# Half of the first layer's weight residuals are made by Pool instead of VectorE

**Profile.** The page is one execution under the profiler, slowest core; times in us unless marked ns, Lnnn a source line. Parts: engine busy times, 40 slices in busy tenths (PEclk is TensorE's granted clock), DMA queues, the critical chain, the costliest instruction groups (busy, mean ns, idle before and its releaser), DMA issues.

```text
span 2709.8 us, 50306 instructions
## 1 busy us (share of the span) xinstructions
PE 2635.2 (97%) x18410; PEld 2012.6 (74%) x18498; DVE 1229.2 (45%) x3180; ACT 1202.5 (44%) x2613; POOL 659.8 (24%) x763
## 2 busy tenths in 40 slices
PE   6999999999999999999999999999999999999998
PEld 5888886677777777777777767777777777777776
DVE  8999965444444444444444443333322333233222
ACT  3766665444444444444443443333434443344342
POOL 2576752311121111111111111111111111111112
PEclk9989999999999999999999999999999999999999
DMA  9798965966455646555442425432435454454321
GB/s 279 214 259 253 255 194 167 286 211 238 163 200 180 228 146 214 210 203 188 154 177 64 146 90 180 140 117 91 170 133 185 156 180 144 174 197 177 131 91 51
DMA packets 263383, 476.62 MB, mean 176 GB/s; under 512 B 41036, under 2 KB 179809, under 8 KB 245090
## 3 DMA queue, kind: packets, MB, share of 16 engines
q1 hardware_dynamic: 234194, 396.81, 44.7%
q0 software_dynamic: 28320, 75.94, 7.8%
q10 hardware_dynamic: 624, 0.67, 0.1%
HBM read 489.36 MB, written 137.97 MB: 232 GB/s over the span
## 4 chain that ended last, share of the span: by engine, by line
PE 86%; DVE 7%; issue 2%; POOL 2%; DMA 1%; SPq 1%; ACT 1%; POOLq 0%; DVEq 0%; ACTq 0%
PE midbank L1562 7%; PE rbank L1520 7%; PE rbank L1562 7%; PE vbank L1520 7%; PE midbank L1565 7%; PE rbank L1565 7%; PE vbank L1527 7%; PE rbank L1525 6%; PE rbank L1567 6%; PE midbank L1567 6%; PE rbank L1527 6%; PE vbank L1525 6%; PE vbank L1505 3%; POOL records L587 2%; PE rbank L909 1%
## 5 line engine op out<-in xcount | busy, mean ns | idle before, releaser
L1346 DVE SCALAR_TENSOR_TENSOR hT_low<-vbank,hT_high 128x512 bf16<-128x512 f32 (+2 forms) x472 | 274.8, 605 | 955.7 <-ACT hT_high L1461 955.3
L1324 POOL DMA_INDIRECT records<-yr,idx x199 | 200.0, 1005 | 911.6 <-DVE idx L1403 647.0
L1324 POOL DMA_INDIRECT out<-yr,idx x199 | 194.1, 975 | 915.6 <-ACT yr L1470 796.9
L1461 ACT ACTIVATE hT_high<-rbank 128x512 fp32r<-128x512 f32 (+2 forms) x472 | 250.7, 531 | 287.6 <-PE rbank L1527 285.7
L1565 PE MATMUL midbank<-down_high,hT_low 128*128 128x264 bf16 (+1 forms) x1592 | 372.5, 279 | 0.0
L1565 PE MATMUL rbank<-down_high,hT_low 128*128 128x264 bf16 (+1 forms) x1592 | 372.4, 279 | 0.0
L1461 ACT ACTIVATE hT_high<-vbank 128x512 fp32r<-128x512 f32 (+2 forms) x472 | 237.6, 529 | 301.5 <-PE vbank L1527 301.5
L1346 DVE SCALAR_TENSOR_TENSOR hT_low<-rbank,hT_high 128x512 bf16<-128x512 f32 (+2 forms) x472 | 285.1, 607 | 187.1 <-ACT hT_high L1461 182.9
L1567 PE MATMUL rbank<-down_low,hT_high 128*128 128x264 bf16 (+1 forms) x1592 | 369.1, 272 | 0.0
L1567 PE MATMUL midbank<-down_low,hT_high 128*128 128x264 bf16 (+1 forms) x1592 | 369.1, 272 | 0.0
L1520 PE MATMUL rbank<-xT_high,up_high 128*128 128x512 f32 (+2 forms) x944 | 340.3, 442 | 2.1 <-DVE hT_low L1346 2.1
(11 more groups left out here) (245 smaller groups left out, 3992.1 us busy)
## 6 DMA issues: line engine op xcount, KB each, us to landing
up_high<-w_high SPq DMA_DIRECT2D x118, 1024.0 KB
down_high<-w_high SPq DMA_DIRECT2D x59, 1056.0 KB
up_low<-w_low SPq DMA_DIRECT2D x118, 512.0 KB
down_high<-w_high SPq DMA_DIRECT2D x59, 1024.0 KB
xt<-records SPq DMA_DIRECT2D x88, 516.0 KB, 6.4
raw<-in_weights SPq DMA_DIRECT2D x128, 256.0 KB, 6.0
w_high<-high SPq DMA_DIRECT2D x128, 256.0 KB, 4.7
down_low<-w_low SPq DMA_DIRECT2D x59, 528.0 KB
```

Source lines behind the costliest of these rows:

```text
L1324: pool.indirect_dma_start(target, bass.IndirectOffsetOnAxis(idx[:, u % 4, s:s + 1], 0), yr[:, u % 3, s, lead:lead + width], None, bounds_c ...
L1346: nc.vector.scalar_tensor_tensor(hT_low[:, u % 2, f, 0:w], hbank[f % 4][:, 0:w], 0.0, hT_high[:, u % 2, f, 0:w].bitcast(f32), ALU.max, ALU ...
L1461: nc.scalar.activation(hT_high[:, u % 2, f, 0:w], hbank[f % 4][:, 0:w], ACT.Relu).then_inc(hT_high_done, 1)
```

**Timings so far.**

- time, median of 3 runs: 2711.4 us (2711.05 to 2712.42)
- the profiled execution: its time, its span: 2711.57 us, 2709.8 us
- busy: TensorE, VectorE, ScalarE, Pool: 2635.2 us (97%), 1229.2 us (45%), 1202.5 us (44%), 659.8 us (24%)
- chain that ended last, by engine: PE 86%, DVE 7%, issue 2%, POOL 2%, DMA 1%
- residuals on VectorE in the first stage (line 606): 64 of 128x512, 42.4 us, mean 683 ns
- scatters on Pool in 0 to 470 us (line 587): 186, 241.2 us, mean 1297 ns

**Reference program.**

```python
# x: (8, 3072, 256); two mixture-of-experts layers with 8 experts, D = 256, F = 1024
X = np.fft.fft(np.fft.fft(x, axis=1), axis=2).real          # rows: 8 * 3072
# layer 1: xn, en are x and expert_emb over (their row norms + 1e-6)
logits = xn @ en.T / tau
# layer 2: logits = x @ w_gate
expert_idx = np.argmax(logits, axis=1)
probs = softmax(logits)
gate_w = probs[np.arange(N), expert_idx]
for e in range(E):
    mask = expert_idx == e
    h = np.maximum(x[mask] @ w1[e], 0.0)
    out[mask] = gate_w[mask, None] * (h @ w2[e])
```

**Patch.** Pieces 4 to 7 of each batch get their residual from Pool, and a semaphore of their own, `low_pooled`; pieces 0 to 3 stay on VectorE. For batch 0 Pool makes them behind its constants. For the later batches it makes pieces 4 and 5 of the next batch ahead of a batch's scatter, and pieces 6 and 7 behind the scatter's first quarter (6 of 24 indirect DMAs). SyncE's stores wait on the new semaphore for these pieces.

```diff
--- before.py
+++ after.py
@@ -365,6 +365,7 @@
         raw_in = [sem(f"raw_in{i}") for i in range(RAWS)]
         high_done = sem("high_done")
         low_done = sem("low_done")
+        low_pooled = sem("low_pooled")
         split_stored = [sem(f"split_stored{i}") for i in range(DEPTH)]
         wg_in = sem("wg_in")
         slots_built = sem("slots_built")
@@ -419,7 +420,10 @@
                 for q in places:
                     n = 8 * b + q
                     buf = n % DEPTH
-                    sp.wait_ge(low_done, n + 1)
+                    if q < 4:
+                        sp.wait_ge(low_done, 4 * b + q + 1)
+                    else:
+                        sp.wait_ge(low_pooled, 4 * b + q - 3)
                     if q >= 4:
                         sp.sem_inc(pieces_begun, 1)
                         sp.wait_ge(w2_crossed, b * 4 + (q - 3))
@@ -576,11 +580,24 @@
             for e in range(E):
                 nc.gpsimd.memset(start_rows[:, e:e + 1], float(e * CAP)).then_inc(init_g, 1)
             build_slots(pool)
+
+            def low_part(b, q):
+
+                n = 8 * b + q
+                pool.wait_ge(high_done, n + 1)
+                nc.gpsimd.tensor_tensor(low[n % DEPTH][:], raw_of(n)[0][:], high[n % DEPTH][:].bitcast(f32), ALU.subtract).then_inc(low_pooled, 1)
+            for q in range(4, 8):
+                low_part(0, q)
             for b in range(B):
-
+                if b + 1 < B:
+                    low_part(b + 1, 4)
+                    low_part(b + 1, 5)
                 pool.wait_ge(routing, b * RT + RT)
                 pool.sem_inc(stores_begun, 1)
                 for s in range(SLOTS):
+                    if b + 1 < B and s == QUARTER:
+                        low_part(b + 1, 6)
+                        low_part(b + 1, 7)
                     if s % QUARTER == 0:
                         k = s // QUARTER
                         pool.wait_ge(mirrored, b * MB + 3 * (k + 1) + (k == 3))
@@ -652,7 +669,8 @@
                 f, g = (v.rearrange("p (k m) -> p k m", m=P) for v in (f, g))
                 add(nc.vector.tensor_tensor(f, b_[1], b_[3], ALU.subtract))
                 add(nc.vector.tensor_tensor(g, b_[1], b_[3], ALU.add))
-                low_part(batch, 4 * h)
+                if h == 0:
+                    low_part(batch, 0)
                 dve.wait_ge(butterfly, prior + 10)
                 c0, c1 = (view(tsum[:, :], i * P, [(2 * P, 3), (1, P)]) for i in range(2))
                 xb = (12 if h == 0 else 42) * P
@@ -661,7 +679,8 @@
                 for at, v, r, base in ((0, f, R2, b_[0]), (1, f, -R2, b_[0]), (3, g, R2, b_[2]), (4, g, -R2, b_[2])):
                     add(nc.vector.scalar_tensor_tensor(view(a4, ubase + at * P, [(6 * P, 3), (1, P)]), v, r, base,
                                                        ALU.mult, ALU.add))
-                low_part(batch, 4 * h + 1)
+                if h == 0:
+                    low_part(batch, 1)
                 dve.wait_ge(butterfly, prior + 16)
                 ur = arena[:, (24 if h == 0 else 30) * P:][:, 0:6 * P]
                 ud = arena[:, (30 if h == 0 else 24) * P:][:, 0:6 * P]
@@ -670,8 +689,10 @@
                     other = 3 - part
                     add(nc.vector.scalar_tensor_tensor(arena[:, at:at + 3 * P], ud[:, other * P:(other + 3) * P], sign * SIN60,
                                                        ur[:, part * P:(part + 3) * P], ALU.mult, ALU.add))
-                low_part(batch, 4 * h + 2)
-                low_part(batch, 4 * h + 3)
+                if h == 0:
+                    low_part(batch, 2)
+                if h == 0:
+                    low_part(batch, 3)
 
             def gate_low(b):
```

**Forecast.** Three loops of almost one length (VectorE, TensorE, Pool) bound the first 390 us; Pool's loop lengthens by 3.7 us in seven rounds, 26 us on 2711.4, giving 2737 us, range 2717 to 2763.

**Effect.** The kernel now needs 1.2% more time.

| | before | after |
|---|---|---|
| median time | 2711.8 us (2711.1 to 2712.4, 4 runs) | 2744.9 us (2743.3 to 2746.0, 4 runs) |
| the profiled execution: time, span | 2711.6 us, 2709.8 us | 2746.0 us, 2744.2 us |
| first routing ends, seventh routing ends (start of the last reciprocal) | 85.5 us, 362.0 us | 91.4 us, 394.2 us |
| the six rounds between them | 276.5 us, 46.1 us each | 302.8 us, 50.5 us each |

The change makes the kernel slower, by a ratio of 1.0119 (95% interval 1.0105 to 1.0134), 33.1 us. It arises in the first stage: of the 34.4 us between the two profiled spans, 5.9 us lie before the end of the first routing, 26.3 us in the six rounds, and 2.2 us behind them.

A forecast was written before the change was run, and what follows sets the result against it.

The forecast's parts named there:

- Pool's added work lies in a loop: First 390 us: Pool's scatter must land before a yrec place is rewritten; VectorE then combines and routes, releasing Pool again.
- A piece costs Pool 1.3 us, twice VectorE: Pool's residual subtractions: each piece taken as 1.3 us, against at least VectorE's 0.65 us.
- the sum: Pool's loop per round: 1.2 us at the head, two pieces of 1.5 us with gaps, less 0.5 us slack: 3.7 us.
- The head of a round loses 1.2 us: Before the first scatter: pieces 4 and 5 wait for ScalarE's rounding, so the second residual delays it, about 1.2 us.
- 3.7 us a round, seven rounds, 26 us: Pool's loop: each of seven rounds carrying pieces loses 3.7 us, adding 26 us to 2711.4 us.
- Four residuals fewer help VectorE's loop: VectorE's round: four residuals removed save about 2.6 us a batch, but not in the stretch from combining to routing.
- The scatter sent at 250.92 us: Round beginning near 226 us: taken as the eighteenth scatter, its landing 7.72 us of the chain before VectorE combines.
- three loops of almost one length: First 390 us: VectorE's work, TensorE's row transform and Pool's scatter landing hold each other, about 46 us a batch.

**Why the prediction was right, and where it was not.**

It forecast 2737 us, slower, for the reason that Pool's added work lies in a loop: from a scatter through its landing, which frees a place in the ring `yrec`, to VectorE's next combining and routing. The measured time was 2744.9 us, and that loop is the largest part that a run took away. With six quarters of `yrec` in place of five, the changed kernel waited for no landing and took 2730.5 us, while the kernel before took 2711.2 us with the same ring. So 14.4 of the 33.1 us are the ring's wait, when it is the first thing taken away. The main cause of the loss as a whole is that Pool's four subtractions a batch do not take work off the rounds: they lengthen Pool's loop, and they make VectorE's own operations longer by more than VectorE was to gain (29.0 us of busy time against some 21). With the ring's wait gone, two more edits together took away another 12.0 us (2718.5 us): Pool fills the tiles with zeros in place of subtracting, so that it reads nothing, and SyncE loads the next x ahead of the stores of Pool's pieces. With the fills alone, the sixth quarter had given 7.3 us in place of 14.4, so these parts are not independent of each other.

Point by point:

- *A piece costs Pool 1.3 us, twice VectorE.* Right for most: 1.27 to 1.51 us for the pieces ahead of a scatter and for the first of two between scatters, against 0.68 us. This agrees with the Trainium skill, GPSIMD Engine Reference, section Engine selection, which says about twice for two inputs. The second of two between scatters mostly took 2.24 to 2.77 us, and the mean of all 32 was 1.57. Two pieces in a row between scatters took 3.6 us, where the sum had 3.0.
- *The head of a round loses 1.2 us, since Pool's second piece ends after the first scatter could start.* It was mis-sized: from the last step of routing to the first scatter took 1.2 to 1.4 us before and mostly 1.3 to 1.7 us after, once 3.3 us. Ahead of that, a small step of the routing went from 0.18 to 0.87 us (medians). From the first to the eighteenth scatter a round takes 3.65 us more.
- *3.7 us a round, seven rounds, 26 us.* Six rounds between the first and the seventh routing lost 26.3 us, 4.4 us each. This term was a little small, and that it came so near is in part luck: with the ring's wait taken away the six rounds still lost 14.0 us to causes that the sum had not priced.
- *What the sum left out: batch 0.* Pool makes its first four residuals behind its constants, from 53.4 us on, where VectorE had made them by 47.4 us; the next x is loaded behind their stores, and the first routing ended 5.9 us later. With batch 0 put back on VectorE alone the kernel took 2742.4 us with a spread of 11.8 us, so how much of the 5.9 us reaches the end by itself stays open.
- *Four residuals fewer help VectorE's loop.* They did not. VectorE was busy for 12.9 us more after the change, with 32 residuals fewer. With Pool filling tiles in place of subtracting, VectorE was busy for 29.0 us less, 0.9 us a piece: that is what the subtractions cost VectorE, against some 0.65 us that a residual had cost it. The prediction had read the reverse in the trace, Pool's constants slowed from 0.51 to 1.18 us once VectorE's next butterflies began, and took from it a price for Pool alone. The stretching is not a sum to be added to the ring's wait, since VectorE would otherwise have waited: with the fills and the five quarters of the changed kernel it still took 2738.7 us.
- *A small slip.* The scatter sent at 250.92 us in the trace of before was called the eighteenth; counted from the start of its round it is the seventeenth, and the landing belongs to the one sent at 252.79. The sum does not change.

What bounds the rounds once the ring's wait is gone: VectorE's stretched operations, the late loads of x and TensorE's own work are all near 48 us a round, so that none gives much when taken away alone. With six quarters, earlier loads of x left 2729.5 us, fills left 2731.4 us, and both together 2718.5 us. TensorE was named in the prediction as one of three loops of almost one length, but its clock was not looked at. In the six rounds its mean granted clock was 0.94 before and 0.90 after; in the changed kernel with six quarters and earlier loads it was 0.90 too, and the same 1642 matmuls took TensorE 11.2 us longer there than in the kernel before with six quarters. So part of what the subtractions cost may come through that clock; this was not tested.

The last 7.3 us over the kernel before with six quarters are, by the trace, mostly the late first round (4.9 us); ScalarE's rounding behind the late stores is seen in the waits too. No run took those away.

**What to carry to other kernels.**

Before moving elementwise work from VectorE to Pool, look at what else Pool carries: here its 24 scatters a batch were one loop of about the same length as VectorE's, and 3.6 us of subtractions between two of them lengthened the round by 4.4 us. Look also at which VectorE operations will run meanwhile, since two-input subtractions on Pool can cost VectorE more than it is spared. Read the granted clock of TensorE beside the waits, since it can change with them. And where several loops have one length, an experiment that takes one away shows little; take them away together, against a control with the same edits.

**What the runs showed of the hardware.**

While Pool subtracted two SBUF tiles of 128x512, VectorE's operations with two SBUF inputs grew by about 1 us each: 1.75 to 2.82 us, 1.76 to 2.71 us. Pool's piece slowed as well, from 1.28 to 2.25 us where it was the second of two. With Pool filling tiles at the same places VectorE's two-input operations kept 1.75 us; only a 24-column add of a scalar in the routing went from 0.18 to 0.56 us, about the 0.52 us of a fill (with subtractions it took 0.87 us). The Trainium skill, Advanced Engine Details and Errata, section GPSIMD Details, says that Pool shares a read and a write interface with VectorE and that it conflicts with VectorE instructions with two SBUF inputs or in a 2-port mode. The conflict with two-input instructions agrees with this trace for Pool's subtractions, and no run here shows the 2-port mode; that fills leave two-input operations alone is measured here. An indirect DMA right behind Pool's subtractions took 2.32 us, and 1.70 us behind fills, where the seventh of a round mostly took 0.98 us before; why was not tested.

One kernel's executions differed with TensorE's granted clock: with batch 0 back on VectorE, 2735.7 us at a mean of 0.987 over the span and 2747.5 us at 0.981. Which of the two follows from the other was not tested.
